# 62 idle transposes among batch 0's heads, an earlier x2 split, last outputs by two engines, and some tasks placed anew

**Trace summary.** One profiled execution on the slowest core, in us unless ns is written; L12 is line 12 of the kernel. 1 busy time (PEld: TensorE's weight loads), 2 busy tenths in 40 slices (PEclk: granted clock), 3 DMA queues, 4 the chain that ended last, 5 costly groups with the idle time before them and its releaser, 6 DMA issues.

```text
span 866.4 us, 13314 instructions
## 1 busy us (share of the span) xinstructions
PE 821.8 (95%) x5476; PEld 791.7 (91%) x5476; DVE 483.1 (56%) x550; ACT 331.4 (38%) x853; POOL 231.3 (27%) x205
## 2 busy tenths in 40 slices
PE   5998979999999998999999999899999999999994
PEld 4898979999989997899999999899999999999994
DVE  5749997899978889768790018621222213121120
ACT  3545547454565364644635343211211112121211
POOL 1759962243612353313344222100000000000000
PEclk9558989999999999999999999999999999999998
DMA  9920441003410033101000045130110102010001
GB/s 225 335 86 6 92 91 55 1 17 90 119 28 29 14 91 95 52 2 41 2 1 28 1 128 178 51 101 1 37 37 21 53 0 74 1 37 1 28 11 36
DMA packets 41756, 49.74 MB, mean 57 GB/s; under 512 B 11488, under 2 KB 32736, under 8 KB 40800
## 3 DMA queue, kind: packets, MB, share of 16 engines
q1 hardware_dynamic: 41264, 48.21, 20.2%
q10 hardware_dynamic: 432, 0.69, 0.3%
HBM read 37.39 MB, written 10.62 MB: 55 GB/s over the span
## 4 chain that ended last, share of the span: by engine, by line
PE 80%; DVE 9%; ACT 4%; POOL 3%; DMA 1%; issue 1%; SPq 0%; ACTq 0%
PE PS L503 23%; PE PS L505 23%; PE PS L504 22%; PE PS L543 3%; DVE qk L1021 2%; PE PS L563 2%; DVE tmp L1009 2%; ACT qkT L758 2%; POOL G L1278 2%; PE PS L641 1%; PE PS L533 1%; PE PS L600 1%; PE PS L551 1%; PE PS L609 1%; DVE tmp L937 1%; DVE sc L947 1%
## 5 line engine op out<-in xcount | busy, mean ns | idle before, releaser
L503 PE MATMUL PS<-XS,WI 128*128 128x288 f32 (+1 forms) x768 | 243.0, 316 | 2.2 <-DVE XS L1204 2.2
L505 PE MATMUL PS<-XS,WI 128*128 128x288 f32 (+1 forms) x768 | 238.8, 311 | 0.0
L504 PE MATMUL PS<-XS,WI 128*128 128x288 f32 (+1 forms) x768 | 238.7, 311 | 0.0
L1278 POOL TENSOR_TENSOR G<-g,G 128x288 fp32r<-128x288 f32 x128 | 149.7, 1170 | 266.2 <-ACT G L813 265.9
L503 PE MATMUL PS<-G,WO 128*128 128x288 f32 x512 | 157.3, 307 | 0.0
L504 PE MATMUL PS<-G,WO 128*128 128x288 f32 x512 | 152.5, 298 | 0.0
L505 PE MATMUL PS<-G,WO 128*128 128x288 f32 x512 | 152.1, 297 | 0.0
L503 PEld LDWEIGHTS PS<-XS,WI 128*128 128x128 f32 x768 | 145.1, 189 | 6.1 <-DVE XS L1204 2.5
L504 PEld LDWEIGHTS PS<-XS,WI 128*128 128x128 f32 x768 | 145.6, 190 | 1.5
L505 PEld LDWEIGHTS PS<-XS,WI 128*128 128x128 f32 x768 | 145.2, 189 | 0.0
L806 ACT ACTIVATE PS<-PS 128x288 f32<-128x288 f32 x128 | 50.7, 396 | 158.9 <-PE PS L505 143.2
(11 more groups left out here) (137 smaller groups left out, 1192.5 us busy)
## 6 DMA issues: line engine op xcount, KB each, us to landing
vb<-v SPq DMA_DIRECT2D x4, 1152.0 KB, 8.1
x_scratch<-x2s SPq DMA_DIRECT2D x8, 576.0 KB, 3.8
XR<-x_scratch SPq DMA_DIRECT2D x6, 768.0 KB, 4.9
out<-osb SPq DMA_DIRECT2D x36, 128.0 KB
qk<-q SPq DMA_DIRECT2D x7, 576.0 KB, 6.6
qk<-k SPq DMA_DIRECT2D x3, 1152.0 KB, 8.2
WIr<-moe_w_in SPq DMA_DIRECT2D x3, 1024.0 KB, 16.2
WOr<-moe_w_out SPq DMA_DIRECT2D x3, 1024.0 KB, 15.2
```

Source lines behind the costliest of these rows:

```text
L503: mm(dst, wt(HI), xt_(HI), start=first, stop=False)
L504: mm(dst, wt(HI), xt_(LO), start=False, stop=False)
L505: return mm(dst, wt(LO), xt_(HI), start=False, stop=last)
L1278: Q.tensor_tensor(G[:, s % NGR, LO], g32[:, s % 2], G[:, s % NGR, HI].bitcast(f32), ALU.subtract).then_inc(g_ready, 1)
```

**Old kernel.**

- median of 3 runs: 868.7 us (860.23 to 872.4)
- the profiled execution: 868.71 us, span of its instructions 866.4 us
- mean granted clock of TensorE in it: 0.961
- busy: TensorE, its weight loads: 821.8 us (95%), 791.7 us (91%)
- busy: VectorE, ScalarE, GpSimd: 483.1 us (56%), 331.4 us (38%), 231.3 us (27%)
- chain that ended last: TensorE 80%, VectorE 9%, ScalarE 4%, GpSimd 3%, DMA 1%
- moved: 49.74 MB in 41756 packets

**Task.**

```python
# attention: a pooled part and a local part, q, k, v: (4, 8, 576, 64)
q_d = q.reshape(B, H, Sd, 4, D).mean(axis=3)          # k_d, v_d alike
out_up = np.repeat(sm_attn(q_d, k_d, v_d), 4, axis=2)
mask = np.abs(pos[:, None] - pos[None, :]) < 4         # 7 neighbours
scores = np.where(mask, scale * np.matmul(q, k.transpose(0, 1, 3, 2)), -1e9)
attn = softmax(scores)
x = (out_up + np.matmul(attn, v)).transpose(0, 2, 1, 3).reshape(B * S, H * D)
# first MLP, 512 -> 2048 -> 512
r = np.maximum(x @ w_in, 0.0)
x2 = (r * r) @ w_out
# second MLP, 512 -> 768 -> 512
h = np.maximum(np.maximum(x2 @ w1, x2 @ w2), x2 @ w3)
out = h @ w_out2
```

**Change tried.** Six edits:

- `heads0` gets 10 idle transposes ahead of head 0's scores, 12 ahead of its transposes, and 10, 10, 5, 5 and 10 ahead of those of heads 1, 2, 4, 5 and 7; before there were 8, ahead of head 1's. Each group names the task whose bank it writes to (`keep_busy(count, task)`) and waits for that bank.
- `QK_AT`, `HEADS_AT`, `X_AT` and `EXP_AT` get new places: batch 1's q, k and heads 2 places sooner; batch 2's heads 2 places later; batch 3's q and k 5 places later, its heads 9; the second three `x` of batch 1 one place and those of batch 2 five places later, the first three of batch 3 by 4; the exponential of chunk 5 a step sooner.
- x2's first part is rounded by ScalarE in step 121 instead of 124, and VectorE makes its low half before the weights of slice 4 instead of slice 5.
- Each output tile is stored by one transfer (`out_moves`), where its two halves lie in one batch.
- In the last chunk VectorE reads tile 1 and the right half of tile 2, ScalarE tile 0 and the left half of tile 2, and ScalarE's own queue stores that left half.
- For that, the last tile of the last chunk is computed in two halves of 256 columns in two PSUM banks, in all six slices.

```diff
-    ADD_IN = {2: [("idle", 8)], 4: [("clear",), ("pooled", 0)], 5: [("pooled", 1)], 6: [("pooled", 2)],
-              7: [("pooled", 3), ("add", 0)], 8: [("pooled", 4)], 9: [("add", 1), ("pooled", 5)]}
-    heads0 = []
+    ADD_IN = {1: [("idle", 12, ("t", 0))], 2: [("idle", 10, X0[0])], 3: [("idle", 10, X0[0])],
+              4: [("clear",), ("pooled", 0)], 5: [("pooled", 1), ("idle", 5, ("t", 4))], 6: [("pooled", 2), ("idle", 5, ("t", 5))],
+              7: [("pooled", 3), ("add", 0)], 8: [("pooled", 4), ("idle", 10, ("t", 7))], 9: [("add", 1), ("pooled", 5)]}
+    heads0 = [("idle", 10, ("t", 0))]
...
-    QK_AT = {1: (1, 2, 0), 2: (2, 13, 1), 3: (4, 9, 1)}
-    HEADS_AT = {1: (1, 4, 0), 2: (2, 15, 1), 3: (4, 11, 0)}
+    QK_AT = {1: (1, 1, 2), 2: (2, 13, 1), 3: (4, 10, 2)}
+    HEADS_AT = {1: (1, 3, 2), 2: (2, 15, 3), 3: (4, 13, 1)}
...
-            2: [(3, 11, 2), (3, 12, 1), (3, 13, 0), (4, 4, 2), (4, 5, 1), (4, 6, 0)],
-            3: [(5, 8, 2), (5, 9, 1), (5, 10, 0), (6, 3, 0), (6, 3, 3), (6, 4, 2)]}
+            2: [(3, 11, 2), (3, 12, 1), (3, 13, 0), (4, 5, 3), (4, 6, 2), (4, 7, 1)],
+            3: [(5, 9, 2), (5, 10, 1), (5, 11, 0), (6, 3, 0), (6, 3, 3), (6, 4, 2)]}
...
-    EXP_AT = {(0, 6): 1, (2, 0): 3, (3, 13): 5, (5, 10): 7}
+    EXP_AT = {(0, 6): 1, (2, 0): 3, (3, 12): 5, (5, 10): 7}
...
+        WHOLE, LEFT, RIGHT = slice(0, DM), slice(0, DM // 2), slice(DM // 2, DM)
+        LAST_ACT = [(0, WHOLE, ACC[0]), (OT - 1, LEFT, ACC[OT - 1])]
+        LAST_DVE = [(1, WHOLE, ACC[1]), (OT - 1, RIGHT, ACC[OT])]
...
+        def out_moves(c, t, cols=slice(0, DM)):
+            first = 2 * (OT * c + t)
+            b, j = first // NJ, first % NJ
+            rows = [(b, j, j + 2)] if j + 1 < NJ else [(b, j, j + 1), (b + 1, 0, 1)]
+            moves = []
+            for b, j0, j1 in rows:
+                dst = out[b * S:(b + 1) * S, cols].rearrange("(g i) n -> i g n", i=GL)[j0 * POOL:j1 * POOL]
+                at = 64 * len(moves)
+                moves.append((dst, osb[at:at + 64 * (j1 - j0), t, cols]))
+            return moves
...
-            def keep_busy(count):
-                bk = bank_of(0, X0[0])
-                pe.wait_ge(att_free[bk], use_of[0, X0[0]])
+            def keep_busy(count, task):
+                bk = bank_of(0, task)
+                pe.wait_ge(att_free[bk], use_of[0, task])
...
-                    exact3(PS[:, ACC[t], :], lambda p: H[:, s % NHR, p, P * t:P * (t + 1)],
-                           lambda p: WO[:, 2 * f + 1, p, :], f == 0, f == NF2 - 1).then_inc(d_done, 1)
+                    split = c == NC2 - 1 and t == OT - 1
+                    for cols, bk in ((LEFT, ACC[t]), (RIGHT, ACC[t + 1])) if split else ((WHOLE, ACC[t]),):
+                        last = exact3(PS[:, bk, :cols.stop - cols.start], lambda p: H[:, s % NHR, p, P * t:P * (t + 1)],
+                                      lambda p: WO[:, 2 * f + 1, p, cols], f == 0, f == NF2 - 1)
+                    last.then_inc(d_done, 1)
...
-                if s == TOTAL - 4:
+                if s == TOTAL - 7:
                     x2_hi_part(0)
...
-                if f == NF2 - 1:
+                if f == NF2 - 2:
                     x2_lo_part(0)
```

More of the change, by code:

```diff
@@ L31, in attention_and_two_mlps @@
     NC2 = T // CT
+    NS = NC2 * NF2
     OT = CT // P
@@ L291, in attention_and_two_mlps @@
         c_done, c_copied, c_max, h_hi, h_ready = (sem(n) for n in ("c_done", "c_copied", "c_max", "h_hi", "h_ready"))
-        d_done, out_evac = sem("d_done"), sem("out_evac")
+        d_done, out_evac, last_evac = sem("d_done"), sem("out_evac"), sem("last_evac")
         out_stored = [sem(f"out_stored{n}") for n in range(OT)]
@@ L342, in x_pieces, with stored @@
                     yield view(dst[64 * e:64 * e + 64, :, :cnt], "p c (m r g) -> p r c m g", r=2, g=NG)[:, r], src
+        def out_moves(c, t, cols=slice(0, DM)):
[8 more added lines that the diff above has]
+            return moves
+        def stored(t, c):
+            return 16 * sum(len(out_moves(n, t)) for n in range(c))
         def first_x(t, part):
@@ L479, in store_out @@
                     sp.wait_ge(out_evac, OT * c + t + 1)
[L480 to L484, removed]
+                    for dst, src in out_moves(c, t):
+                        sp.dma_start(dst, src).then_inc(out_stored[t], 16)
             load_x2(0)
@@ L493, in _ @@
                     load_x2(c + 2)
-                store_out(c)
+                if c + 1 < NC2:
+                    store_out(c)
+            sp.wait_ge(out_evac, OT * (NC2 - 1) + 1)
+            for t, cols in ((0, WHOLE), (1, WHOLE), (OT - 1, RIGHT)):
+                if t:
+                    sp.wait_ge(last_evac, t)
+                for dst, src in out_moves(NC2 - 1, t, cols):
+                    sp.dma_start(dst, src).then_inc(out_stored[t], 16)
             for t in range(OT):
-                sp.wait_ge(out_stored[t], 32 * NC2)
+                sp.wait_ge(out_stored[t], stored(t, NC2 - 1) + 16 * len(out_moves(NC2 - 1, t)) * (2 if t == OT - 1 else 1))
         @block.tensor
@@ L663, in down @@
                 last.then_inc(down_done, 1)
-            NS = NC2 * NF2
             def up2(s):
@@ L702, in _ @@
                 if task[0] == "idle":
-                    keep_busy(task[1])
+                    keep_busy(task[1], task[2])
                 elif task[0] == "clear":
@@ L897, in read_out @@
                     if c:
-                        act.wait_ge(out_stored[t], 32 * c)
+                        act.wait_ge(out_stored[t], stored(t, c))
                     A(osb[:, t], PS[:, ACC[t], :], ACT.Copy).then_inc(out_evac, 1)
-            for s in range(NC2 * NF2):
+            for s in range(NS):
                 c, f = divmod(s, NF2)
@@ L912, in _ @@
                     read_x2(NCH - 1)
-            read_out(NC2 - 1)
+            for t, cols, bk in LAST_ACT:
+                act.wait_ge(d_done, OT * (NS - 1) + t + 1)
+                act.wait_ge(out_stored[t], stored(t, NC2 - 1))
+                A(osb[:, t, cols], PS[:, bk, :cols.stop - cols.start], ACT.Copy).then_inc(out_evac, 1)
+            act.wait_ge(out_evac, OT * (NC2 - 1) + len(LAST_ACT))
+            for dst, src in out_moves(NC2 - 1, OT - 1, LEFT):
+                act.dma_start(dst, src).then_inc(out_stored[OT - 1], 16)
         @block.vector
@@ L1223, in _ @@
                     x2_lo_part(c + 1)
+            for t, cols, bk in LAST_DVE:
+                dve.wait_ge(d_done, OT * (NS - 1) + t + 1)
+                dve.wait_ge(out_stored[t], stored(t, NC2 - 1))
+                V.tensor_copy(osb[:, t, cols], PS[:, bk, :cols.stop - cols.start]).then_inc(last_evac, 1)
         @block.gpsimd
```

**Outcome.** New time over old: 0.9705, so faster.

The changed kernel takes 842.43 us, the median of 4 runs (842.31 to 844.02); the kernel before, on the same chip, 870.45 (860.23 to 872.4). The ratio is 0.9705, with a 95% interval of 0.9627 to 0.9784. The forecast was 843 us. The profiled execution took 842.53 us, its span is 840.8 us, and the mean granted clock 0.990 where it was 0.961.

A forecast was written before the change was run, and what follows sets the result against it. TensorE, busy 95% of the span, was taken as the bound, at half clock in batch 0's heads. 866.4 - 11.8 - 6.5 - 1 - 2.2 - 5 = 839.9 us, plus 2.3 around it and half a microsecond: 843 us, range 836 to 859.

The forecast's parts named there:

- The heads' stage: Batch 0's heads, up to the first copy of x: with the clock held, 11.8 us sooner, between 8 and 12.7.
- The bound of GpSimd: End of the heads' stage: weight splits keep GpSimd's part of x from starting before about 54 us, 12.7 us sooner.
- Does the clock hold?: Heads' stage: 62 idle transposes keep TensorE at full clock, since transposes alone raised it from 8 to 18.5 us.
- Rival B: Heads' stage: the clock falls all the same; 861.6 us, or about 854 if it falls halfway; chance 0.20.
- The moved tasks of the batches 2 and 3: First MLP steps: tasks moved later meet ready data and save TensorE's waits; 6.5 us, bounds 2 and 8.8.
- Batch 1: Chunk 2: VectorE waits for these heads, so tasks 2 places sooner gain 1 us of 0 to 1.6.
- x2: Before x2's first columns: splitting them earlier removes TensorE's wait for the low half, 2.2 us, at least 0.
- The end: After the last matmul: one 8-row transfer a tile uses 8 DMA engines; 5 us, between 0 and 6.
- Together nothing: Last chunk: half reads save 0.2 us, the split tile costs at most 0.5 us; counted together as nothing.
- The sum: Whole kernel: 839.9 us of span, 842.2 with what lies around it, 843 us with the split tile.
- C: Later stages: the clock holds but ScalarE's order or four-engine transfers take gain back; 848 or 852.5 us; chance 0.11.
- D: Heads' stage and chunk 0: GpSimd's splits slow beside denser VectorE work and become the bound; up to 885 us; chance 0.03.

The follow-up runs named there:

- e4_idle_late: The changed kernel without the first 22 idle transposes (8 at head 1, 12 at head 2, then 5, 5 and 10); 853.71 us, ratio 0.9833.
- e3_idle_30: The changed kernel with only the first 10 and 12 idle transposes and the 8 of before, the other 32 left out; 854.81 us, ratio 0.9846.
- e5_no_moves: The changed kernel with all task places of before; 851.8 us, ratio 0.9776.
- e12_after_again: The changed kernel itself, unedited, measured again on another chip; 842.39 us, ratio 0.9727.
- The combination: The changed kernel plus idle transposes at chunk 1's boundary, batch 1's old places, one transfer a tile and no second reader or split tile; 840.73 us.
- e9_b1_back: The changed kernel with only batch 1's q, k and heads at their places of before; 842.45 us, ratio 0.9687.

**Why the prediction was right, step by step.**

**The heads' stage: right in its times.** I expected the exponentials of the heads 4 and 7 and the copy of x at 33.6, 42.9 and 52.8 us; they come at 33.32, 42.73 and 52.48. The term was 11.8 us and chunk 1 starts 11.84 sooner. The bound of GpSimd, "can't start before about 54", was as near as I feared: it starts at 54.44 and has no gap from 33.3 to 52.5. What I took for the pacing engine is right only in part. In the changed kernel the chain that ended last runs over VectorE from 33.7 to about 39.5 us, over ScalarE to 44.2 (I had ScalarE dense for all of it), and then over TensorE to the copy of x, the last 10 idle transposes in it:

```profile
44.24 1.31 PE PS L606 x10
...
51.76 0.69 PE PS L637 x6
```

I had put them at 0.6 us; up to 1.3 us lie on the chain. GpSimd could have begun its part of x 0.7 us sooner at most, so what a faster TensorE would still gain is not shown. I had expected the cold start of the first MLP to be gone; it isn't, its 12 matmuls still take 3.22 us. The sum had nothing for it, so the error costs nothing there. But the term is that of the profiled execution, whose clock was low for the whole stage. Among the 32 single runs of the kernel before that stand beside the experiments the mean clock goes from 0.952 to 0.971 and the time from 860.2 to 873.8 us, the low clocks with the long times. With the idle transposes alone the medians moved by 7.1 us, without them alone by 7.8; the profiles say 10.1 and 11.0.

**Does the clock hold? Right, on one of two arguments.** That the clock rises with nothing but transposes ahead of it was read from the earlier trace rows; e4_idle_late shows it once more, 0.50 before and 0.99 behind 12 of them. The Trainium skill, TensorE: Matmul & The Clock Gate, Part 4 on PE-mode transpose, says the opposite, and this case disagrees: the changed kernel holds 1.00 where the kernel with 8 has 0.50. The page's times are for bf16 and these are float32, so the two need not be the same operation; the traces don't say. Rival B's other half was true: in e3_idle_30 the heads' matmuls don't keep the clock, and it falls at 29 us. I had costed the 22 in the gap as those that save the clock and the other 40 as a price of 4.3 us. They aren't a mere price; without 32 of them the gain is gone.

**The moved tasks of the batches 2 and 3: the mechanism right, the term 1 us too small.** 7.5 us instead of 6.5. I expected a new wait of 1 to 3 us ahead of chunk 7, as VectorE would be late. It isn't: its last sum comes 18.6 us sooner, as far as TensorE. Its waits for the exponentials of the chunks 5 and 7 shrank by 1.8 and 5.2 us, 7.0 together, and e5_no_moves has both back. I had counted the one of chunk 7 (5.6) and had nothing for that of chunk 5, whose exponential was placed a step sooner; in its place I had 0.7 us of slack, which wasn't used. In this profile no wait above 0.4 us is left at x tasks; in e12_after_again those of batch 1 wait 1.7 us.

**Batch 1: wrong, no gain.** I counted 1 us of gain, since VectorE waits for these heads. The tasks came 2 places nearer to ScalarE's copies of q and k, and TensorE stands before them, as the timeline of the changed kernel shows:

```profile
124.21 0.55 PE L557 MATMUL PS<-ident,prs 128*128 128x128 f32 x3 [0.66 <-ACT qkT L787]
129.62 0.68 PE L571 MATMUL PS<-qkT 64*72 64x144 f32 x4 [1.66 <-ACT qkT L787]
```

The clock is 0.72 from 130 to 136 us. Before, there was one such wait of 0.69 us. The step that failed is the overlap: I asked who waits for the moved task and not what the moved task waits for. In place of the 1 us the runs show nothing clear of the scatter: 192.7 to 194.4 us up to chunk 4 with the tasks moved, 193.3 to 193.5 in three profiles with them where they were (e5_no_moves, with its fall of the clock at 240 us, needs 196.5). The clock's fall behind the two waits isn't in every profile either; e12_after_again has the waits and not the fall.

**x2: right,** 2.2 us in the profiles against 2.2, with the medians at 1.2.

**The end: right in size, and its cause isolated.** I took 5 us and 0.5 for the split tile; together with the rest it is 4.7 us. "Together nothing" for the half reads was right too: 0.3 us.

**The sum:** by the profiles, 11.0 up to chunk 4 (expected 12.8), 7.5 (6.5) and 7.0 (6.7), so 25.6 us against 26.0. That it came out at 843 so closely is in part luck: the stretch up to chunk 4 fell 1.8 us short and the later moves gave 1 us more. The changed kernel's second profile has chunk 4 at 306.10 us, 0.6 sooner, so the misses themselves are near the scatter. Of the rivals, C and D show nothing: GpSimd's splits of w_in have a median of 1283 ns and a maximum of 2402 in the changed kernel, as before:

```profile
L1291 POOL TENSOR_TENSOR WI<-WIr,WI x16: 1270/1283/2402, 31.7 to 97.7; 128x512 fp32r<-128x512 f32 x16
```

**What to carry to other kernels.**

Where TensorE is full and yet at half clock, read what it did before the fall. Filling that wait with idle matmuls of full width pays only if the work behind it holds the clock too, so here the fill had to go on through the whole stage of small matmuls. A task that is moved sooner has to be checked on both sides, against those who wait for it and against the copies that it waits for itself. And the last output transfer is worth a look at how many engines it keeps busy, since nothing covers it.

**What I had not expected of the hardware.**

- A TensorE that is busy for 18.00 of 18.00 us, two thirds of its matmuls small, stays at 1.2 GHz (e4_idle_late, 39 to 57 us), and 2.62 us of full-width transposes at half clock are followed by 2.4 GHz (the same run, 27.8 to 30.4 us).
- Much of the scatter between single runs goes with the granted clock. The kernel before took 860.2 to 862.2 us at a mean clock of 0.970 or 0.971, and 870.0 to 872.7 at 0.952 or 0.953. The combination has one fall left before its last matmul, from 58 to 61.5 us at the start of the first MLP (0.51), and five of its six runs lie within 0.6 us, all at 0.996 or 0.997.
- The fall isn't the same in every execution of a kernel. With all 62 idle transposes one profile of e9_b1_back still shows 0.79 from 20 to 60 us, and with the 40 late ones one run came to 843.65 us. What decides it in a single execution stays open.
